# Channel attention and a fused FFN on one core: the first FFN matmul in seven block products, with both batches scored ahead

**Profile.** One profiled execution on the slowest core, in us unless ns is written; L12 is line 12 of the kernel. 1 busy time (PEld: TensorE's weight loads), 2 busy tenths in 40 slices (PEclk: granted clock), 3 DMA queues, 4 the chain that ended last, 5 costly groups with the idle time before them and its releaser, 6 DMA issues.

```text
span 1190.7 us, 16429 instructions
## 1 busy us (share of the span) xinstructions
PE 1166.5 (98%) x6732; PEld 1149.8 (97%) x6732; DVE 558.3 (47%) x691; ACT 298.5 (25%) x356; POOL 38.3 (3%) x23
## 2 busy tenths in 40 slices
PE   7879999999999999999999999999999999999998
PEld 6759999999999999999999999999999999999998
DVE  4697555554655445443344334433433344334433
ACT  3433222222322323222222222222212222222221
POOL 0570000000000000000000000000000000000000
PEclk9989999999999999999999999999999999999999
DMA  7760020020200000000000000000000000000000
GB/s 268 258 219 27 27 82 24 26 105 26 105 26 0 26 27 26 27 1 26 26 27 26 26 27 26 26 26 17 9 26 26 26 26 26 26 26 26 13 11 16
DMA packets 30506, 53.87 MB, mean 45 GB/s; under 512 B 2832, under 2 KB 21264, under 8 KB 30480
## 3 DMA queue, kind: packets, MB, share of 16 engines
q1 hardware_dynamic: 30480, 53.49, 13.4%
HBM read 41.16 MB, written 12.32 MB: 45 GB/s over the span
## 4 chain that ended last, share of the span: by engine, by line
PE 94%; DVE 3%; DMA 2%; ACT 0%; issue 0%; SPq 0%; DVEq 0%; ACTq 0%
PE ps_o L376 44%; PE ps_h L361 44%; PE ps_s L290 2%; PE ps_s L275 2%; DMA qk<-k_dram 2%; DVE square_sum L528 1%; PE ps_s L330 1%; PE ps_o L330 1%; DVE wp_lo L549 1%; DVE v_lo L549 0%; DVE k_scale L559 0%; DVE wp_hi L547 0%; DVE q_scale L560 0%; SPq L187 0%; PE ps_h L299 0%
## 5 line engine op out<-in xcount | busy, mean ns | idle before, releaser
L547 DVE CAST g_hi<-g_raw 128x752 fp32r<-128x752 f32 x256 | 141.2, 551 | 533.4 <-PE ps_o L376 532.1
L471 ACT ACTIVATE g_raw<-ps_h 128x752 f32<-128x752 f32 x256 | 203.8, 799 | 719.6 <-PE ps_h L361 719.6
L376 PE MATMUL ps_o<-g_lo,wo_hi 128*128 128x376 f32 x1024 | 342.0, 334 | 0.0
L361 PE MATMUL ps_h<-v_hi,wp_hi 128*128 128x376 f32 x1024 | 341.8, 334 | 0.0
L376 PE MATMUL ps_o<-g_hi,wo_hi 128*128 128x376 f32 x1024 | 341.5, 334 | 0.0
L361 PE MATMUL ps_h<-v_hi,wp_lo 128*128 128x376 f32 x1024 | 340.9, 333 | 0.0
L376 PE MATMUL ps_o<-g_hi,wo_lo 128*128 128x376 f32 x1024 | 340.5, 333 | 0.0
L361 PE MATMUL ps_h<-v_lo,wp_hi 128*128 128x376 f32 x1024 | 340.0, 332 | 0.0
L549 DVE TENSOR_TENSOR g_lo<-g_raw,g_hi 128x752 fp32r<-128x752 f32 x256 | 241.4, 943 | 8.8
L361 PEld LDWEIGHTS ps_h<-v_hi,wp_hi 128*128 128x128 f32 x1024 | 192.8, 188 | 0.3
L361 PEld LDWEIGHTS ps_h<-v_lo,wp_hi 128*128 128x128 f32 x1024 | 192.3, 188 | 0.3
(11 more groups left out here) (73 smaller groups left out, 312.9 us busy)
## 6 DMA issues: line engine op xcount, KB each, us to landing
v_raw<-v_t_dram SPq DMA_DIRECT2D x64, 188.0 KB, 2.7
out_t_dram<-out_sb SPq DMA_DIRECT2D x32, 376.0 KB, 2.7
qk<-q_dram SPq DMA_DIRECT2D x30, 384.0 KB, 4.3
qk<-k_dram SPq DMA_DIRECT2D x30, 384.0 KB, 5.2
w_in_raw<-w_in_dram SPq DMA_DIRECT2D x4, 512.0 KB, 5.9
wo_raw<-w_out_dram SPq DMA_DIRECT2D x4, 512.0 KB, 7.8
qk<-q_dram SPq DMA_DIRECT2D x2, 256.0 KB, 2.8
qk<-k_dram SPq DMA_DIRECT2D x2, 256.0 KB, 3.0
```

Of the source, the lines that this page charges most:

```text
L361: mm = nc.tensor.matmul(ps_h[:, 2 * (j % 2) + i, 0:TOK], w, x, start=(n == 0), stop=(n == len(steps) - 1))
L376: mm = nc.tensor.matmul(ps_o[:, c, 0:TOK], w[:, 2 * j + i, d], x[j % 2][:, i, :], start=(j == 0 and i == 0 and n == 0), stop=(j == PAIRS - ...
L471: nc.scalar.activation(g_raw[j % 2][:], ps_h[:, 2 * (j % 2):2 * (j % 2) + 2, 0:TOK], ACT.Silu).then_inc(g_ready[j % 2], 1)
L547: nc.vector.tensor_copy(hi, raw).then_inc(rounded, 1)
```

**Timings so far.**

- Median of 3 executions: 1190.23 us (1189.24 to 1191.07)
- Span of the profiled execution: 1190.7 us
- TensorE busy: 1166.5 us (98%), 6732 instructions
- VectorE busy: 558.3 us (47%)
- ScalarE busy: 298.5 us (25%)
- GpSimd busy: 38.3 us (3%)
- Chain that ended last: PE 94%, DVE 3%, DMA 2%
- HBM read, written: 41.16 MB, 12.32 MB

**Task.**

```python
# q, k, v: (2, 6016, 256), w_in: (256, 2048), w_out: (2048, 256), all float32; tau = 1
qn = q / (norm(q, axis=1) + 1e-6)
kn = k / (norm(k, axis=1) + 1e-6)
s = kn.transpose(0, 2, 1) @ qn / tau          # (2, 256, 256)
a = exp(s - s.max(-1)); a /= a.sum(-1) + 1e-9
x = (v @ a).reshape(12032, 256)
h = x @ w_in                                  # (12032, 2048)
out = (h * sigmoid(h)) @ w_out
```

**Patch.** The first FFN matmul is taken over two tiles (752 tokens, a step) at once. For each pair of row blocks it is a 2x2 by 2x2 block product, with the two halves of the 256 channels as the inner blocks, and it is made by the Strassen-Winograd scheme: seven products of three matmuls in place of eight. The sums of weight blocks (`sum_a`) are made once for each batch, the sums of `v` blocks (`sum_v`) once for each step, and the sums of products partly by accumulation in PSUM and partly by five additions on VectorE for each pair; the order of the 24 output matmuls of a pair and step changes with it. All scores of both batches are made ahead of the FFN, as plain fp32 matmuls, from a ring of eight slots; `score_split` is gone. The fold is made by 16 fp32 matmuls of 512 columns for each batch in place of 48 split ones. GpSimd does only constants; ScalarE makes the rounded copies that VectorE and GpSimd made. The core of the diff:

```diff
+A12, A22, A11, S1, S2, S3, S4 = range(7)
+B11, B21, B22, T1, T2, T3, T4 = range(7)
...
+            for m in range(CHUNKS):
+                load_chunk(0, m)
...
+            for m in range(6):
+                load_chunk(1, m)
+            sp.dma_start(w_in_raw[:], w_in.rearrange("(c p) f -> p c f", p=P)).then_inc(w_in_loaded, 16)
+            for m in range(6, 10):
+                load_chunk(1, m)
+            load_v(0, 0)
...
+            for m in range(10, CHUNKS):
+                load_chunk(1, m)
+            sp.wait_ge(v_split, 3)
+            load_v(0, 1)
...
+            def fold(n, bank):
+                f, c = n // CK, n % CK
+                for j in range(CK):
+                    mm = nc.tensor.matmul(ps_h[:, bank, :], probs[:, j, c * P:(c + 1) * P],
+                                          w_in_raw[:, j, f * BANK:(f + 1) * BANK], start=(j == 0), stop=(j == CK - 1))
+                mm.then_inc(wp_summed, 1)
...
+            def product(pair, par, bank, a, t, start, stop):
+                w_hi, w_lo = a_hi(pair)[:, a, :], a_lo(pair)[:, a, :]
+                x_hi, x_lo = b_hi[par][:, t, :], b_lo[par][:, t, :]
+                nc.tensor.matmul(ps_h[:, bank, 0:TOK], w_hi, x_hi, start=start, stop=False, skip_group_check=True)
+                nc.tensor.matmul(ps_h[:, bank, 0:TOK], w_hi, x_lo, start=False, stop=False, skip_group_check=True)
+                return nc.tensor.matmul(ps_h[:, bank, 0:TOK], w_lo, x_hi, start=False, stop=stop,
+                                        skip_group_check=True)
+            def first_products(n, pair, par):
+                pe.wait_ge(silu_11, n + 1)
+                product(pair, par, BANK_P1, A11, B11, True, False).then_inc(p1_done, 1)
+                pe.wait_ge(u_made, n + 1)
+                product(pair, par, BANK_P6, S2, T2, True, True).then_inc(p6_done, 1)
+                pe.wait_ge(c12_made, n + 1)
+                product(pair, par, BANK_P5, S1, T1, True, False).then_inc(p5_done, 1)
+                pe.wait_ge(c21_made, n + 1)
+                product(pair, par, BANK_P7, S3, T3, True, False).then_inc(p7_done, 1)
+            def last_products(n, pair, par):
+                pe.wait_ge(u1_copied, n + 1)
+                product(pair, par, BANK_P1, A12, B21, False, True).then_inc(p2_done, 1)
+                pe.wait_ge(u5_made, n + 1)
+                product(pair, par, BANK_P5, S4, B22, False, True).then_inc(p3_done, 1)
+                pe.wait_ge(c22_made, n + 1)
+                product(pair, par, BANK_P7, A22, T4, False, True).then_inc(p4_done, 1)
+            def output(block_, half, g_hi, g_lo, i, start, stop):
+                for c in range(CK):
+                    d = slice(c * P, (c + 1) * P)
+                    out = ps_o[:, CK * half + c, 0:TOK]
+                    nc.tensor.matmul(out, wo_hi[:, block_, d], g_hi[:, i, :], start=start, stop=False)
...
+                    mm = nc.tensor.matmul(out, wo_lo[:, block_, d], g_hi[:, i, :], start=False, stop=stop)
+                return mm
+            def first_outputs(n, it, pair):
+                pe.wait_ge(lo_a, n + 2)
...
+                output(2 * pair + 1, 1, g_hi_a, g_lo_a, 0, pair == 0, False)
...
+                output(2 * pair, 0, g_hi_a, g_lo_a, 1, pair == 0, False).then_inc(o1_done, 1)
...
+            def last_outputs(n, pair):
+                pe.wait_ge(lo_b, n + 2)
+                mm = output(2 * pair, 1, g_hi_b, g_lo_b, 0, False, pair == PAIRS - 1)
...
+                output(2 * pair + 1, 0, g_hi_b, g_lo_b, 1, False, pair == PAIRS - 1).then_inc(o2_done, 1)
...
+            def step(it, par, opening=False, folding=False, reloaded=False):
+                pe.wait_ge(v_split, 3 * it + 3)
+                for pair in range(PAIRS):
+                    n = PAIRS * it + pair
+                    if opening:
+                        pe.wait_ge(a_split, pair + 1)
...
+                    first_products(n, pair, par)
+                    if opening and pair == 0:
+                        sum_norms(1)
+                    else:
...
+                        first_outputs(n - 1, it if pair else it - 1, (pair - 1) % PAIRS)
...
+                    if folding:
+                        pe.wait_ge(u_made, n + 2)
+                        fold(pair, BANK_P6)
+                    last_products(n, pair, par)
+                    if not (opening and pair == 0):
+                        last_outputs(n - 1, (pair - 1) % PAIRS)
...
+            for m in range(CHUNKS):
+                score_chunk(0, m)
+            for m in range(CHUNKS):
+                score_chunk(1, m)
+                if m == 1:
+                    sum_norms(0)
+                if m == 5:
                     turn_probs(0)
...
+                if m == 9:
...
+                    for n in range(FOLDS):
+                        if n >= 4:
+                            pe.wait_ge(wp_copied, n - 3)
+                        fold(n, n % 4)
+            pe.wait_ge(norms_rooted, 1)
+            pe.wait_ge(wp_copied, FOLDS)
+            pe.wait_ge(wo_split, WO_PARTS)
+            step(0, 0, opening=True)
+            step(1, 1, folding=True)
+            pe.wait_ge(wp_copied, 2 * FOLDS)
+            with pe.Fori(1, STEPS // 2) as it:
+                step(2 * it, 0)
...
+            last_outputs(PAIRS * ALL - 1, PAIRS - 1)
...
+                    if opening and pair == 0:
+                        copy_scores()
+                    act.wait_ge(p1_done, n + 1)
+                    act.wait_ge(c21_made, n + 1)
+                    nc.scalar.activation(u[:], ps_h[:, BANK_P1, 0:TOK], ACT.Copy).then_inc(u1_copied, 1)
...
+                        round_b(n - 1)
...
+                    if not closing and pair == 2:
...
+                    if not closing and pair == 4:
+                        round_t(it + 1, 1 - par)
+                    act.wait_ge(c22_made, n + 1)
+                    nc.scalar.activation(h_a[:, 0, :], h_a[:, 0, :], ACT.Silu).then_inc(silu_22, 1)
+                    act.wait_ge(p2_done, n + 1)
+                    act.wait_ge(lo_a, n + 1)
+                    nc.scalar.activation(h_a[:, 1, :], ps_h[:, BANK_P1, 0:TOK], ACT.Silu).then_inc(silu_11, 1)
+                    act.wait_ge(silu_22, n + 1)
+                    act.wait_ge(silu_11, n + 2)
...
+                    nc.scalar.activation(g_hi_a[:], h_a[:], ACT.Copy).then_inc(hi_a, 1)
...
+                    nc.scalar.activation(h_b[:], h_b[:], ACT.Silu).then_inc(silu_b, 1)
...
+                    if pair == 0 and not opening:
+                        copy_out(it - 1)
...
+            def sum_a(b, pair):
...
+                a12, a22, a11, a21 = (wp_raw[:, pair, i, :] for i in range(4))
+                link(nc.vector.tensor_tensor(sums[:, 0, :], a21, a22, ALU.add))
+                nc.vector.tensor_tensor(sums[:, 2, :], a11, a21, ALU.subtract)
+                link(nc.vector.tensor_tensor(sums[:, 1, :], sums[:, 0, :], a11, ALU.subtract))
+                nc.vector.tensor_tensor(sums[:, 3, :], a12, sums[:, 1, :], ALU.subtract).then_inc(a_summed, 1)
...
+                for pair in range(PAIRS):
+                    n = PAIRS * it + pair
+                    dve.wait_ge(u1_copied, n + 1)
+                    dve.wait_ge(p6_done, n + 1)
+                    nc.vector.tensor_tensor(u[:], ps_h[:, BANK_P6, 0:TOK], u[:], ALU.add).then_inc(u_made, 1)
+                    dve.wait_ge(u_made, n + 2)
+                    dve.wait_ge(p5_done, n + 1)
+                    dve.wait_ge(lo_a, n + 1)
+                    nc.vector.tensor_tensor(h_a[:, 0, :], ps_h[:, BANK_P5, 0:TOK], u[:], ALU.add).then_inc(u5_made, 1)
+                    dve.wait_ge(u5_made, n + 1)
+                    dve.wait_ge(p7_done, n + 1)
+                    nc.vector.tensor_tensor(h_a[:, 0, :], ps_h[:, BANK_P7, 0:TOK], h_a[:, 0, :], ALU.add).then_inc(
+                        c22_made, 1)
+                    if not (opening and pair == 0):
+                        split_b(n - 1)
+                    if opening and 1 <= pair < PAIRS - 1:
+                        split_a(0, pair + 1)
...
+                    dve.wait_ge(lo_b, n + 1)
+                    nc.vector.tensor_tensor(h_b[:, 0, :], ps_h[:, BANK_P5, 0:TOK], u[:], ALU.add).then_inc(c12_made, 1)
+                    dve.wait_ge(p4_done, n + 1)
+                    nc.vector.tensor_tensor(h_b[:, 1, :], ps_h[:, BANK_P7, 0:TOK], u[:], ALU.add).then_inc(c21_made, 1)
+                    dve.wait_ge(hi_a, n + 1)
+                    nc.vector.tensor_tensor(g_lo_a[:], h_a[:], g_hi_a[:].bitcast(F32), ALU.subtract).then_inc(lo_a, 1)
+                    if opening and pair < PAIRS - 2:
+                        sum_a(0, pair + 2)
+                    if reloading and pair == PAIRS - 1:
+                        split_a(1, pair)
+                    if not closing and 1 <= pair <= 3:
+                        sum_v(it + 1, pair - 1)
+                    if not closing and 4 <= pair <= 6:
...
```

(281 more changed lines are left out.)

510 lines of the change are left out of this document (220 added, 290 removed).

**Outcome.** The kernel now needs 5.7% less time.

| | before | after |
|---|---|---|
| Median | 1190.65 us (1189.24 to 1192.37, 4 executions) | 1123.03 us (1122.78 to 1123.29, 4 executions) |
| Ratio | | 0.943, 95% interval 0.9416 to 0.9443 |
| Span of the profiled execution | 1190.7 us | 1121.0 us |
| TensorE, VectorE, ScalarE busy | 1166.5, 558.3, 298.5 us | 1110.2, 741.4, 639.3 us |

A forecast was written before the change was run, and what follows sets the result against it. TensorE was taken to bound the kernel, with 94% of the span. The terms 1190 - 66 + 17 - 24 + 4 + 3 gave 1124 us and a count of parts 1117; it took 1120, between 1104 and 1142.

The forecast's parts named there:

- 384 x 0.171 = 66 us: First FFN matmul: one product in eight removed, 384 matmuls at 0.171 us, -65.7 us, all on TensorE's path.
- The strongest way to the other side: FFN pairs: TensorE waiting over 0.55 us in each of 128 pairs cancels the gain; 0.7 us gives 1210 us; slower 0.05.
- The estimate of 4.5 us of VectorE work for each pair: Steady FFN pairs: five PSUM additions about 0.5 us each and two splits of 0.94 us, fitting into TensorE's 7.7 us.
- 3 us on the first step: First FFN step: waits, where VectorE also makes weight sums and norms, may cost 3 us.
- 269 GB/s: Opening: load rate taken for 29.6 MB of q, k, weights and first v, giving 110 us before the FFN.
- -24 for the scores: FFN: batch 1's late scores, 2% of the chain, leave it, -24 us.
- up to +4 for the fold: Batch 1's fold in the FFN: 16 fp32 matmuls near 0.86 us cost about the same or 4 us more.
- +17 for the start: Opening: first FFN work moves from 94.9 us to about 112 because all loads come ahead of it, +17 us.
- 1124 us by adding differences: Whole kernel: 1190 - 66 + 17 - 24 + 4 + 3 = 1124 us.
- 1117 by counting the parts: Whole kernel: 112 + 5760 x 0.171 (985) + 14 + 6 = 1117 us.
- 14 and 6: Last two terms, in us, of the count 112 + 985 + 14 + 6 = 1117; the prediction does not say what they cover.

The follow-up runs named there:

- the first one here: Changed kernel with eight plain products per pair in place of seven, no block sums or VectorE additions, TensorE's hardware loop kept: 1190.01 us, ratio 0.9995.

**Why the prediction was right, and which terms were off.**

**The main cause is the removed product.** The FFN's 6144 matmuls became 5760, all on TensorE's path, and a step of 752 tokens fell from 65.7 to 61.7 us, 16 x 4 = 64 us. With the eight plain products put back alone (everything else of the change kept, TensorE's loop over batch 0 written out), the kernel took 1180.6 us against 1123.0: the seven products are worth 57.6 us of the 67.6, after their own sums have taken back some 7 us. The prediction had 384 x 0.171 = 66 us, with no gap in the steady steps; both were right.

**The chains through ScalarE and VectorE held.** The strongest way to the other side was that TensorE would wait for product, copy, addition, SiLU and split by more than 0.55 us in each pair. In the steady steps it does not wait: TensorE's pace is 0.171 us a matmul before and after. With 1.85 us more put on VectorE in every pair, a steady step lengthened by 0.9 us, 0.1 us for each pair, so the margin was about 1.75 us. The estimate of 4.5 us of VectorE work for each pair fits the terms that it counted: five additions of 0.55 us and two splits of 0.93 us are 4.6. It left out the sums and splits of `v`, with which VectorE is busy for 5.0 us a pair.

**The waits were under-sized.** The prediction put 3 us on the first step. That step took 65.6 us; with eight products it took 65.0, though it had 24 matmuls (4.1 us) more: about 4.8 us of waits. And it left out the step in which batch 1's weight sums are made and split on VectorE. That one took 63.5 us and the next 62.4 in place of 61.7, 2.4 us in all. Together the waits are 7 us, where the prediction had 3.

**The start of the FFN was computed from a false limit.** The prediction took 269 GB/s, the mean rate of the first 30 us before, as what the loads can do, and got 110 us for 29.6 MB and a start at 112. The loads then ran at 355 and 391 GB/s, and the FFN started at 104.8. The 269 was no limit of the transfers. In the plain stretch before, a chunk was asked for every 2.59 us, the time of its six score matmuls at 0.43 us; TensorE was busy for 12.8 of 12.9 us there, and the loads moved 287 GB/s because no more was asked for. The mean is lower still because TensorE also stood for loads in those 30 us, 4.4 us for the first one and 0.9 and 2.2 us later, with only three slots to load into. After the change TensorE sets the start: 188 score matmuls at 0.432 (81 us), 16 fold matmuls at 0.86 (14 us), norms and transposes (3.4 us) and 5 us of first loads make 103. Eight slots are not needed for it: with four the kernel took 1123.0 us again, with three 1129.6.

**The staging pays for itself and a little more.** Eight products with the new staging took 1180.6 us against 1190.8, -10.1 us. By the traces: the start +10.0 (105.3 us against 95.4); the late scores of batch 1 out of the first tiles -25.7 (12 chunks of 2.14 us each between the pairs); and batch 1's norms, transposes and fold, 17.2 us where they had been 14.3, +2.9. With 65.8 us in place of 65.7 for a step, +1.6, that makes -11.2, and the two profiled spans are 11.5 apart. The prediction had -24 for the scores and up to +4 for the fold, both near; its +17 for the start was too much by 7 (the kernel as changed starts at 104.8, +9.4).

**That it came so near was in part luck.** The prediction reached 1124 us by adding differences and 1117 by counting the parts, and took 1120. The differences, measured on the two profiled spans (1190.7 and 1121.0): products -63.4 against -66, start +9.4 against +17, late scores -25.7 against -24, fold and norms +2.9 against +4, waits +7.2 against +3. They sum to -69.6 where the spans differ by 69.7, so nothing is left over (the medians differ by 67.6; a span is that of one execution); the prediction's sum to -66. Its start was 7 us too late, and that hid that the waits were 4 us too few and the products 3 us too many. The count of parts, 112 us of start, 985 of matmuls, 14 and 6 (which the prediction does not name; 14 is the time of the fold), had the start 7 us too late as well. On the other side it was short by 3 us of matmul pace, 3 us of batch 1's norms and transposes, and 7 us of waits and ends of the pipeline: the waits of 7.2 us, 3.8 us from the last matmul to the end of the span and 2.0 us by which the measured time exceeds the span are 13 us where it had 6.

**What to carry to other kernels.**

Before a transfer rate is used as a bound, look at the times between issues: equal gaps that match the consumer's time for one chunk mean that the rate is demand, and a mean over stretches in which the consumer stands still is no limit either. A scheme that trades TensorE work for VectorE work was worth its full matmul count here where the other engines' chains ended ahead of need; check the few steps that carry extra work apart from the steady ones, since the waits collect there. And a control kernel has to be read like any other: the first one here ran into a stop of its own and, taken as it was, would have given the staging's gain to the products.

**What the runs showed of the hardware.**

Three kernels with a hardware loop of two steps on TensorE differ in the matmuls in its body: 720 in the changed kernel, 768 in the one with eight plain products and in the one with a product made twice. The first never stopped at the loop's return; the others stopped twice, by 2.5 to 2.9 us of "issue" each time (no wait that the profile shows), and then ran at the lower clock for a while. With the loop written out the stops were gone. Transfers of the instruction queue go with it. DMA of the changed kernel from 374 to 494 us, in batch 0's loop, and of the looped eight-product kernel from 392 to 512 us:

```profile
q1 hardware_dynamic: 2240, 3.08, 7.9%
```

```profile
q1 hardware_dynamic: 2240, 3.08, 7.7%
q8 instruction: 5, 0.08, 0.3%
```

The first fetches nothing more in its loop, which is what a body that stays resident would show; the second goes on fetching packets of 16 KB. Around its first stop, from 376 to 387 us, it fetched four within 11 us:

```profile
q8 instruction: 4, 0.07, 2.6%
```

So the stop goes with the fetching of the loop's head again; that the one causes the other is argued from this, not shown. The Trainium skill, "Advanced Engine Details and Errata", section "ISA Cache", gives TensorE 128 KB of instruction cache in lines of 16 KB with 256 instructions; the size of the packets agrees, and the size of the cache no run here shows. In batch 1's loop, of nearly the same body, the kernel with eight products fetched nothing either (800 to 920 us) and never stopped; why its first loop differs is open, and so is the size of body at which the fetching begins.

The loads reached 391 GB/s from HBM (30 to 60 us) with the ring of eight refilling. The Trainium skill, "DMA: Bandwidth & Descriptors", section "Where 436 GB/s comes from", has the HBM side binding at about 358 GB/s for a core; the measurement, with one core running, is above that and decides.

A plain fp32 matmul of 512 columns took 0.86 us and one of 256 columns 0.43. The Trainium skill, "FP8 and Floating Point Precision", section "TensorE Precision Notes", says that true fp32 takes four passes; at 2.4 GHz that is 0.85 and 0.43 us by an estimate from that page, and the trace agrees.
